# Two products instead of four for the row of maxima, and a new order around it, in a fused attention and expert kernel

**Trace summary.** The page is one execution under the profiler, slowest core; times in us unless marked ns, Lnnn a source line. Parts: engine busy times, 40 slices in busy tenths (PEclk is TensorE's granted clock), DMA queues, the critical chain, the costliest instruction groups (busy, mean ns, idle before and its releaser), DMA issues.

```text
span 1138.2 us, 18246 instructions
## 1 busy us (share of the span) xinstructions
PE 1115.3 (98%) x6632; PEld 1025.8 (90%) x6633; DVE 500.1 (44%) x1038; ACT 408.9 (36%) x762; POOL 252.7 (22%) x326
## 2 busy tenths in 40 slices
PE   5999999999999999999999999999999999999998
PEld 5999999999889898989998999899999999999997
DVE  6556565768334343434343433544333333333222
ACT  5555555534223332323332333333223222222222
POOL 8566567721110101010101012510010100100000
PEclk9999999999999999999999999999999999999999
DMA  8888777534534343534343735511101110100000
GB/s 191 208 230 191 186 167 165 125 119 147 175 131 167 113 174 104 174 111 166 120 166 120 164 123 150 204 55 38 48 19 47 38 47 18 37 28 0 28 1 28
DMA packets 88703, 128.62 MB, mean 113 GB/s; under 512 B 33532, under 2 KB 43004, under 8 KB 88640
## 3 DMA queue, kind: packets, MB, share of 16 engines
q1 hardware_dynamic: 76128, 96.06, 29.5%
q0 software_dynamic: 7280, 21.77, 6.5%
q10 hardware_dynamic: 5232, 9.96, 3.0%
HBM read 87.52 MB, written 31.06 MB: 104 GB/s over the span
## 4 chain that ended last, share of the span: by engine, by line
PE 96%; DVE 3%; ACT 1%; issue 1%; DVEq 0%; ACTq 0%
PE bank L1551 25%; PE bank L1553 24%; PE bank L1552 24%; PE bank L1669 9%; PE bank L1585 3%; PE bank L1651 2%; PE bank L1650 2%; PE bank L1715 2%; PE bank L1598 2%; PE bank L1630 1%; PE bank L1847 1%; DVE negmax L1129 1%; PE bank L1618 0%; DVE k_aux L1089 0%; ACT xth L933 0%
## 5 line engine op out<-in xcount | busy, mean ns | idle before, releaser
L1522 DVE SCALAR_TENSOR_TENSOR gg<-tt,bank 128x384 f32<-128x384 f32 x96 | 53.2, 554 | 198.6 <-ACT tt L1059 198.6
L1059 ACT ACTIVATE tt<-bank 128x384 f32<-128x384 f32 x96 | 47.2, 492 | 229.1 <-PE bank L1553 227.5
L1669 PE MATMUL bank<-v_aug,ex 128*128 128x128 f32 x960 | 129.3, 277 | 0.0
L1669 PEld LDWEIGHTS bank<-v_aug,ex 128*128 128x128 f32 x960 | 121.8, 192 | 2.3
L1129 DVE TENSOR_REDUCE negmax<-bank 128x1 fp32r<-128x576 f32 (+4 forms) x160 | 83.5, 540 | 82.3 <-PE bank L1585 79.5
L773 POOL DMA_INDIRECT xg<-x_rows,idx x37 | 35.2, 952 | 321.7 <-DVE xtl L1392 313.1
L892 ACT ACTIVATE ex<-bank 128x448 f32<-128x448 f32 (+2 forms) x128 | 61.0, 502 | 84.9 <-PE bank L1651 84.9
L1398 DVE SCALAR_TENSOR_TENSOR ht1l<-bank,ht1h 128x384 fp32r<-128x384 f32 (+1 forms) x64 | 31.4, 490 | 119.5 <-ACT ht1h L937 119.4
L1398 DVE SCALAR_TENSOR_TENSOR ht0l<-bank,ht0h 128x384 fp32r<-128x384 f32 (+1 forms) x64 | 31.4, 490 | 111.9 <-ACT ht0h L937 109.7
L937 ACT ACTIVATE ht1h<-bank 128x384 fp32r<-128x384 f32 (+1 forms) x64 | 28.0, 438 | 145.5 <-PE bank L1553 145.5
L1551 PE MATMUL bank<-xth,wa 128*128 128x256 f32 (+1 forms) x252 | 78.2, 310 | 1.6 <-issue 1.1
(11 more groups left out here) (234 smaller groups left out, 2918.1 us busy)
## 6 DMA issues: line engine op xcount, KB each, us to landing
stage<-in_moe_w SPq DMA_DIRECT2D x64, 512.0 KB, 3.9
y_slots<-gb SPq DMA_DIRECT2D x42, 256.0 KB, 3.8
k_raw<-in_k_t SPq DMA_DIRECT2D x30, 288.0 KB, 5.2
y_slots<-ybuf ACTq DMA_DIRECT2D x15, 512.0 KB, 3.6
v_tr<-in_v_t SPq DMA_DIRECT2D x16, 288.0 KB, 5.2
q_raw<-in_q_t SPq DMA_DIRECT2D x15, 288.0 KB, 4.1
k_aux<-k_hl SPq DMA_DIRECT2D x30, 144.0 KB, 2.9
q_lh<-q_aux SPq DMA_DIRECT2D x30, 144.0 KB, 3.4
```

The lines of the kernel that those rows point to most:

```text
L1059: a.activation(tt[:], bank[:, 3 + f % 4, 0:T2], ACT.Relu, bias=0.5, scale=1.0 / 6.0).then_inc(relu_ready, 1)
L1522: d.scalar_tensor_tensor(out=gg[f % 2][:], in0=tt[:], scalar=1.0, in1=bank[:, 3 + f % 4, 0:T2], op0=ALU.min, op1=ALU.mult).then_inc(g_read ...
L1669: last = t_.matmul(bank[:, O_BANK + i, t * ON:t * ON + WN], ex[h % 2][:, at:at + P], v_all[pair % 2][:, v_at:v_at + WN], start=c == 0, sto ...
```

**Starting point.**

| | before |
|---|---|
| median of three runs | 1139.2 us |
| profiled execution, its own time | 1140.0 us |
| its span | 1138.2 us |
| PE busy | 1115.3 us (98%) |
| DVE, ACT, POOL busy | 500.1, 408.9, 252.7 us |
| chain that ended last | PE 96%, DVE 3%, ACT 1% |
| granted TensorE clock | 9 (90% or more) in every slice |

**Task.**

```python
scores = scale * np.matmul(q, k.transpose(0, 1, 3, 2))
scores = np.where(block_i >= block_j, scores, -1e9)        # blocks of 64 tokens
scores = scores - np.max(scores, axis=-1, keepdims=True)
attn = np.exp(scores); attn /= attn.sum(-1, keepdims=True) + 1e-09
attn_out = np.matmul(attn, v)
# x = attn_out as (2304, 512); top2 of x @ w_gate + softplus(x @ w_noise) * noise
out[mask] += top2_w[mask, k, None] * (np.maximum(x[mask] @ w1[e], 0) @ w2[e])
h = x @ w_in;  return (h * np.clip(h + 3, 0, 6) / 6) @ w_out
```

**Change tried.**

`negmax` now holds two groups of columns instead of four: each carries two full tiles' columns, at 96 and 64, and the fifth tile's column stands at 32 of the first, so `max_row` has two products. ScalarE copies the row in three pieces, two of 2 x 128 elements and one of 64. It does so first in its turn, before the high part of q, and two of the four exponentials come before the high part of k. The first of the three products (two matmuls each) of output tile 2 moves in front of the maxima of tile 3. GpSimd's sends for batch 0 go in two groups of five at heads 21 and 24, and all ten of batch 1 behind the loop, instead of two a head from head 23 on.

```diff
-        negmax = [sb(att, f"negmax{i}", [P, FULL, MROW + 2], F32R) for i in range(2)]
+        negmax = [sb(att, f"negmax{i}", [P, 2, MROW + 2], F32R) for i in range(2)]
+        MAX_AT = [(0, MROW), (0, BLK), (1, MROW), (1, BLK), (0, BLK // 2)]
...
-        SEND_AT = [STEP_AT[0][8] + 4, STEP_AT[0][8] + 4 + NT]
+        SEND_AT = {STEP_AT[0][8] + 2: range(NT), STEP_AT[0][8] + 5: range(NT, NK)}
...
             for h in range(4, BH):
                 low_parts(h)
-                for b, at in enumerate(SEND_AT):
-                    if at <= h < at + NT:
-                        send(b, (2 * (h - at), 2 * (h - at) + 1))
+                if h in SEND_AT:
+                    send(0, SEND_AT[h])
                 if h >= 6 and h % 3 == 0 and (h - 6) // 3 < WPE:
                     split((h - 6) // 3)
-                for b, at in enumerate(SEND_AT):
-                    if at <= h < min(at + NT, BH - 1):
-                        pool.wait_ge(tokens_sent, 16 * NK * b + 32 * (h - at + 1))
-            send(1, range(2 * (BH - SEND_AT[1]), NK))
+                if h in SEND_AT:
+                    pool.wait_ge(tokens_sent, 16 * SEND_AT[h][-1] + 16)
+            send(1, range(NK))
...
                 act.wait_ge(row_out, h + 1)
-                a.activation(q_aux[MROW:MROW + 1, r, 0:512], bank[MROW:MROW + 1, ROW_BANK, :], ACT.Copy)
-                a.activation(q_aux[MROW:MROW + 1, r, 512:S], bank[BLK:BLK + 1, ROW_BANK, 0:BLK], ACT.Copy
+                row = q_aux[MROW:MROW + 1, r, 0:FULL * P].rearrange("p (n i q) -> p n i q", n=2, i=2)
+                for i, at in enumerate((MROW, BLK)):
+                    a.activation(row[:, :, i, :], bank[at:at + 1, ROW_BANK, 0:2 * P].rearrange("p (n q) -> p n q", n=2),
+                                 ACT.Copy)
+                a.activation(q_aux[MROW:MROW + 1, r, FULL * P:S], bank[BLK // 2:BLK // 2 + 1, ROW_BANK, 0:BLK], ACT.Copy
                              ).then_inc(row_placed, 1)
...
             for h in range(3, BH + 3):
+                max_row(h - 3)
                 if h < BH:
                     high_q(h)
-                max_row(h - 3)
+                exps(h - 3, (0, 1))
                 if h < BH:
                     high_k(h)
-                exps(h - 3)
+                exps(h - 3, (2, 3))
...
-                at = (t, MROW) if t < FULL else (0, BLK)
-                d.reduce_max(negmax[h % 2][:, at[0], at[1]:at[1] + 1], max_view(t), AX.X, negate=True).then_inc(max_done, 1)
+                n, at = MAX_AT[t]
+                d.reduce_max(negmax[h % 2][:, n, at:at + 1], max_view(t), AX.X, negate=True).then_inc(max_done, 1)
...
-                for t in range(FULL):
-                    last = t_.matmul(bank[0:MROW + 2, ROW_BANK, t * P:(t + 1) * P], negmax[h % 2][:, t, :],
+                for n in range(2):
+                    last = t_.matmul(bank[0:MROW + 2, ROW_BANK, n * P:(n + 1) * P], negmax[h % 2][:, n, :],
                                      ident_r[:], start=True, stop=True)
...
                 if out_:
                     outputs(h, (0, 1))
+                    outputs(h, (2,), (0, 1))
                 if more:
                     maxima(h + 2, (3,))
                 if out_:
-                    outputs(h, (2,))
+                    outputs(h, (2,), (1, 3))
```

More of the change, by code:

```diff
@@ L881, in max_row, with exps @@
                 act.wait_ge(row_out, h + 1)
-                a.activation(q_aux[MROW:MROW + 1, r, 0:512], bank[MROW:MROW + 1, ROW_BANK, :], ACT.Copy)
-                a.activation(q_aux[MROW:MROW + 1, r, 512:S], bank[BLK:BLK + 1, ROW_BANK, 0:BLK], ACT.Copy
+                row = q_aux[MROW:MROW + 1, r, 0:FULL * P].rearrange("p (n i q) -> p n i q", n=2, i=2)
[3 more added lines that the diff above has]
+                a.activation(q_aux[MROW:MROW + 1, r, FULL * P:S], bank[BLK // 2:BLK // 2 + 1, ROW_BANK, 0:BLK], ACT.Copy
                              ).then_inc(row_placed, 1)
-            def exps(h):
-                for n, (lo, hi) in enumerate(EXP_PARTS):
+            def exps(h, parts):
+                for n in parts:
+                    lo, hi = EXP_PARTS[n]
                     act.wait_ge(st_ready, 4 * h + n + 1)
@@ L1653, in scores, with outputs @@
                     last.then_inc(st_ready, 1)
-            def outputs(h, tiles):
+            def outputs(h, tiles, part=None):
                 pair, i = h // 2, h % 2
@@ L1666, in outputs @@
                     pe.wait_ge(exp_done, 4 * h + (1, 2, 3, 4, 4)[t])
-                    for c in range(t + 1):
+                    for c in range(*part or (0, t + 1)):
                         at, v_at = ex_at(c, t * P), (i * NT + c) * ON
```

**Estimate beforehand.** TensorE was taken to bound the kernel where the change acts. From 1139.2 us, 7.5 us for the products came off, less a little that closes up: 1132.0 us, range 1129.0 to 1136.5.

**Outcome.** The kernel now needs 0.79% more time.

The changed kernel is slower: 1147.73 us median of six runs (1146.32 to 1152.9) beside 1138.97 us for the kernel before (now of six runs as well), a ratio of 1.0079 with a 95% interval of 1.0059 to 1.0100. The profiled execution took 1146.44 us, its span 1144.5.

The account below looks back on a forecast made before the run.

Parts of the forecast that it names:

- The two products taken out of each head: TensorE, row of maxima: two of four products fewer in 32 heads save 0.236 us a head, 7.5 us in all.
- VectorE's reduction in front of the maxima of tile 3: Before TensorE's maxima: fewer products would leave a hole behind the reduction; the output product moved there fills it.
- ScalarE's longer copy of the row of maxima: Before the scores: three pieces take 0.96 us instead of 0.80; over 0.4 us of slack is left.
- Putting the query copy behind the row delays nothing that is due within two heads: ScalarE's turn in each head: copying the query after the row of maxima holds up nothing due within two heads; no cost.
- GpSimd's work isn't due while it sends token numbers: GpSimd in the heads: the sends free it from waits such as 2.41 us, but its work isn't due then.
- The strongest way to the other side: Before the expert stage: late low parts bring the list some 8 us later, TensorE idles, about 1140 us, no faster.

**Why the prediction was wrong.**

The forecast was 1132.0 us, about 7 us faster than before; the kernel took 1147.7, 8.8 us slower. The main cause: the change moves ScalarE's copy of the high part of k behind the first two exponentials of its turn. SyncE, whose instructions run in order, waits for that copy, and the loads of the next pair's v stand behind it in the same turn. They land late, and TensorE waits 15.0 us for v in 12 pairs. With the copy alone put back in front of the exponentials, the changed kernel took 1131.3 us; with the late copy alone, the kernel before took 1154.0 us instead of 1139.0.

- The two products taken out of each head are worth what they take to issue, 7.5 us in all: right. With the loads of v issued first, so that no wait for v is left, the gate products, one group for each pair of heads, start at 66.69, 80.23 and 93.77 us, 13.54 apart, against 14.0 before (69.56, 83.57, 97.56): 0.46 us for two heads, 0.23 a head against the 0.24 forecast. With the k copy put back the kernel is 7.6 us faster than before, all told. With the loads of v issued first it is 10.2 us faster, more than the forecast had: its span is 10.6 us shorter, 8.0 us of it in TensorE's busy time (1115.3 to 1107.3) and 2.6 in its waits (19.5 to 16.9 in sum).
- Neither VectorE's reduction in front of the maxima of tile 3 nor ScalarE's longer copy of the row of maxima would eat the gain: right. In the changed kernel's trace those maxima start at 231.61, right behind the reduction's end at 231.56. The row's pieces take 0.76 and 0.21 us, 0.97 in all against the 0.96 worked out, and end 0.49 us before the scores.
- "Putting the query copy behind the row delays nothing that is due within two heads": this is the step that failed, by what it left out. With the query copy still behind the row, and only the k copy put back, the gain was there. But the same edit of ScalarE's order also moves the k copy behind two exponentials, so that SyncE's wait for it ends 2.55 us later against the pair's first outputs; the prediction has no term for this and gives no reason for none. What was due was not the maxima of the copied head, two heads away, but SyncE's queue, in which loads of other data stand behind that wait. From a pair's first outputs to the landing of the next pair's v took 11.9 us before (with the median landing), in a pair of 14.0: a slack of 2.1 us. The later copy takes 2.55 of it and the shorter pair 0.46, 3.0 in all, and what is missing became the waits of 1.25 us on average. The page before could not warn, as these loads were never waited for; the timeline of SyncE's queue could have.
- GpSimd's work isn't due while it sends token numbers: nearly right. One 0.9 us wait for v, in the kernel with the k copy put back, did hang on a group of five sends, which GpSimd issued for 6.0 us in front of low parts that SyncE's loads waited for.
- The strongest way to the other side was that the token list would come some 8 us later and TensorE idle before the expert stage, at about 1140 us. The low parts did stay at 226 to 230 us and the list was loaded 8.4 us later, at 243.87 us, but TensorE had no wait for the rows gathered by it. The cause was that the heads ran late: with the k copy put back the list was loaded at 228.39 us, ahead of the 235.44 before, as the prediction had it. The loss was elsewhere, and larger.

The Trainium skill, DMA: Bandwidth & Descriptors, section "Anatomy of one DMA — SWDGE (gpsimd) path", states, in a section on GpSimd's path, that DMA engines don't wait on semaphores: "any semaphore wait happens on the issuing sequencer before dispatch". The traces agree for SyncE's queue: v's loads, whose own wait (for TensorE's outputs) came to 0.8 us in the whole trace, stood behind a wait for k, the last of them 4.88 us, and with that wait put behind them TensorE's waits for v were gone. The same page, section "Issuing engines are not separate DMA queues", calls the time that a sequencer takes to start a DMA "usually small relative to the DMA itself". For one DMA the trace agrees: the issue of the last load of v took 0.61 us, beside 5.7 us to its landing. But nine issues stand in a row there, and from the first to the start of the last they took 4.88 us, nearly as long as that landing.

**What to carry to other kernels.**

An instruction that moves on one engine has to be followed to everyone who waits for it, and then to what stands behind that wait in the same in-order queue, even if it's unrelated; here the slack was 2.1 us, the move took 2.55, and TensorE came to wait 15.0 us in all. Put loads that wait for little in front of transfers that wait for another engine: that alone took the changed kernel from 1147.7 to 1128.8 us, the fastest of all that were run. When a stage gets shorter, the loops around it that were hidden (a load's issue and landing per pair) lose slack by the same amount.

**What the runs showed of the hardware that was not expected.**

A wait of TensorE may cost more than itself, by the clock. In the kernel before with the late k copy alone, a wait of 1.75 us for v ended at 115.27 us; the granted clock then fell. Windows of that trace (stretch, its length, busy time of PE, PEld, DVE, ACT and POOL, granted clock, DMA share, GB/s):

```profile
114.00:115.00 1.00, 0.00 (x0) 0.00 (x0) 0.93 (x5) 0.35 (x2) 0.92 (x2) 1.00 1.12 261
115.00:116.00 1.00, 0.73 (x7) 0.73 (x7) 0.58 (x1) 0.00 (x0) 1.00 (x2) 1.00 1.03 244
116.00:117.00 1.00, 1.00 (x9) 0.96 (x8) 0.52 (x1) 0.00 (x0) 0.92 (x3) 0.82 0.80 171
117.00:118.00 1.00, 1.00 (x6) 1.00 (x5) 0.17 (x1) 0.00 (x0) 1.00 (x2) 0.50 0.14 36
118.00:119.00 1.00, 1.00 (x6) 1.00 (x5) 0.05 (x1) 0.54 (x1) 0.47 (x1) 0.50 0.04 7
119.00:120.00 1.00, 1.00 (x5) 0.91 (x5) 0.97 (x4) 0.20 (x1) 0.00 (x0) 0.50 0.00 0
120.00:121.00 1.00, 1.00 (x10) 1.00 (x10) 0.24 (x2) 0.92 (x2) 0.00 (x0) 0.97 0.00 0
```

For over 3 us TensorE ran at the lower of its two levels, 1.2 GHz (0.50), and began 5 to 6 matmuls in a microsecond instead of 10; the pair took 17.5 us, beside 15.6 and 15.2 for the pairs before and after it (from the start of one's gate products to the next's). The length of the wait alone doesn't decide: in the trace of the changed kernel, waits of 2.06 us (to 82.35) and 2.05 us (to 172.07) left the granted clock at 1.00. What else it took isn't shown. The runs of the changed kernel spread in the same sense: mean granted clocks of 0.998 to 0.999 go with 1146.3 to 1146.4 us, 0.997 and 0.996 with 1149.0 and 1149.3, and 0.994 with 1152.9. That the waits for v bring the clock down in those runs too is likely but not shown, since only one of them was traced, at 0.999.
